# Up-projections by seven block products instead of eight, on tiles of 512 tokens, in two passes per layer

**Trace summary.** How to read it: one execution, slowest core, us unless ns; L and a number is a source line. 1 busy time by engine, 2 the same in 40 slices (tenths; PEclk the granted TensorE clock), 3 DMA queues, 4 the chain that set the end, 5 groups by cost and what they waited for, 6 DMA issues and landing times.

```text
span 1187.9 us, 21042 instructions
## 1 busy us (share of the span) xinstructions
PE 1149.0 (97%) x9024; PEld 1077.1 (91%) x9024; DVE 442.6 (37%) x812; ACT 413.8 (35%) x1042; POOL 7.6 (1%) x7
## 2 busy tenths in 40 slices
PE   4699999999999999999999999999999999999998
PEld 3699999999999999999999999999999999999997
DVE  3465434334343343333456323232323323232322
ACT  3454334334343343433446222232322223232322
POOL 0000000000000000000001100000000000000000
PEclk9999999999999999999999999999999999999999
DMA  8143212113121122120333001010100101010000
GB/s 277 54 167 135 81 46 72 46 46 116 45 72 46 46 78 68 62 73 2 106 126 127 34 1 54 1 54 1 54 1 15 39 1 54 1 54 1 27 1 26
DMA packets 24348, 68.52 MB, mean 58 GB/s; under 512 B 2624, under 2 KB 2752, under 8 KB 24256
## 3 DMA queue, kind: packets, MB, share of 16 engines
q1 hardware_dynamic: 19648, 51.39, 12.5%
q10 hardware_dynamic: 4608, 15.80, 3.9%
HBM read 54.59 MB, written 12.58 MB: 57 GB/s over the span
## 4 chain that ended last, share of the span: by engine, by line
PE 93%; ACT 2%; DVE 1%; issue 1%; ACTq 0%
PE h_ps L297 14%; PE h_ps L295 14%; PE h_ps L296 14%; PE acc_ps L318 8%; PE acc_ps L320 8%; PE acc_ps L327 8%; PE acc_ps L319 8%; PE acc_ps L328 8%; PE acc_ps L326 7%; PE att_ps L280 1%; ACT probs L416 1%; PE att_ps L260 1%; PE att_ps L267 1%; PE att_ps L287 1%; DVE act_tmp L599 1%
## 5 line engine op out<-in xcount | busy, mean ns | idle before, releaser
L295 PE MATMUL h_ps<-x_hi,w_hi 128*128 128x384 f32 x1024 | 346.2, 338 | 5.5 <-DVE x_lo L586 4.7
L297 PE MATMUL h_ps<-x_hi,w_lo 128*128 128x384 f32 x1024 | 345.2, 337 | 0.0
L296 PE MATMUL h_ps<-x_lo,w_hi 128*128 128x384 f32 x1024 | 344.4, 336 | 0.0
L443 ACT ACTIVATE act_tmp<-h_ps 128x384 f32<-128x384 f32 x256 | 125.9, 492 | 513.2 <-PE h_ps L297 513.1
L295 PEld LDWEIGHTS h_ps<-x_hi,w_hi 128*128 128x128 f32 x1024 | 193.3, 189 | 12.6 <-DVE x_lo L586 5.7
L296 PEld LDWEIGHTS h_ps<-x_lo,w_hi 128*128 128x128 f32 x1024 | 193.4, 189 | 4.8
L297 PEld LDWEIGHTS h_ps<-x_hi,w_lo 128*128 128x128 f32 x1024 | 193.3, 189 | 0.0
L318 PE MATMUL acc_ps<-g_hi,w_hi 128*128 128x384 f32 x512 | 179.6, 351 | 0.0
L599 DVE SCALAR_TENSOR_TENSOR act_tmp<-act_tmp,sb_sb 128x384 f32<-128x384 f32 x128 | 79.1, 618 | 256.9 <-ACT act_tmp L443 256.9
L597 DVE TENSOR_TENSOR act_tmp<-h_ps,act_tmp 128x384 f32<-128x384 f32 x128 | 71.3, 557 | 273.5 <-ACT act_tmp L443 273.5
L320 PE MATMUL acc_ps<-g_hi,w_lo 128*128 128x384 f32 x512 | 172.2, 336 | 0.0
(11 more groups left out here) (62 smaller groups left out, 698.8 us busy)
## 6 DMA issues: line engine op xcount, KB each, us to landing
qkv_sb<-qkv_in SPq DMA_DIRECT2D x93, 320.0 KB, 4.2
w_raw<-w_in ACTq DMA_DIRECT2D x28, 512.0 KB, 3.2
x_scratch<-y SPq DMA_DIRECT2D x8, 768.0 KB, 3.6
x_raw<-x_scratch SPq DMA_DIRECT2D x8, 768.0 KB, 5.9
out<-y SPq DMA_DIRECT2D x7, 768.0 KB, 4.2
w_raw<-w_in SPq DMA_DIRECT2D x2, 512.0 KB, 7.3
qkv_sb<-w_in ACTq DMA_DIRECT2D x2, 512.0 KB, 7.0
out<-y SPq DMA_DIRECT2D x3, 256.0 KB, 2.0
```

The lines of the kernel that those rows point to most:

```text
L295: pe.matmul(h, wh, x_hi[:, k], start=(i == 0), stop=False, skip_group_check=True)
L296: pe.matmul(h, wh, x_lo[:, k], start=False, stop=False, skip_group_check=True)
L297: mm = pe.matmul(h, wl, x_hi[:, k], start=False, stop=(i == KD - 1), skip_group_check=True)
L443: nc.scalar.activation(act_tmp[:, m % 2], h_ps[:, m % 2, 0:TILE], ACT.Tanh if second(T0) else ACT.Relu).then_inc(act_done, 1)
```

**Timings so far.**

| what | value |
|---|---|
| time, median of 3 runs | 1188.28 us (1187.81 to 1188.57) |
| time of the profiled execution, and its span | 1189.67 us, 1187.9 us |
| TensorE, matmuls busy | 1149.0 us (97%), 9024 matmuls |
| TensorE, weight loads busy | 1077.1 us (91%), 9024 loads |
| VectorE busy | 442.6 us (37%) |
| ScalarE busy | 413.8 us (35%) |
| GpSimd busy | 7.6 us (1%) |
| granted TensorE clock | 0.999 of full speed |
| chain of waits that ended last | TensorE 93% of the span |

**Task.**

```python
a = softmax(scale * q_c @ k_full.T)          # 32 queries, 64 keys; 4 x 8 x 24 chunks, head size 64
out[:, :, c] = a @ v_full
x = out.transpose(0, 2, 1, 3).reshape(3072, 512)
h = x @ w_in                                 # (3072, 512) @ (512, 2048)
r = np.maximum(h, 0.0)
g = s * (r * r) + b
x = g @ w_out                                # (3072, 2048) @ (2048, 512)
h = x @ w_in2
g = h - np.tanh(h)
return g @ w_out2
```

**Patch.**

- Tiles have 512 tokens (6 of them). Each layer runs in two passes over halves of F; a half has four rounds ("duets") of 256 of F. A round's up-projection is a product of 2 x 2 blocks, done by Strassen's algorithm in Winograd's form: seven products of 256 columns, each over two slices of 128 of the contraction, three matmuls each.
- The sums of blocks of weights and of x that this needs are made by GpSimd; ScalarE and VectorE split them into hi and lo. x has seven split operands per tile and not four slices.
- `h_ps` has two banks; products are added up in them, and VectorE and ScalarE make the four blocks of h from copies and sums (`s1`, `u2`, `u3`).
- The down-projection has 512 columns everywhere (8 items of 3 matmuls per round) and runs one round behind, woven between the seven products.
- Partial sums of the first pass of each layer and the attention's output are stored in DRAM, and loaded again in the second pass. The weights of the next pass are prepared during the last tile of a pass.
- Attention is done in four quads per tile, within the first pass.

```diff
-TILE = 384
+TILE = 512
+HALF = TILE // 2
 TILES = TOKENS // TILE
 KD = D // P
-M = F // P
 G = TILE // P
-CHUNKS = P // CHUNK
+PASSES = 4
+DUETS = F // 2 // (2 * P)
+N_PASS = TILES * DUETS
+N_ALL = PASSES * N_PASS
+W_ALL = PASSES * DUETS
...
+ORDER = (1, 6, 2, 7, 5, 4, 3)
+BANK_A = (1, 2, 5, 3)
+OPENS = (1, 5, 6)
+W_SLOT = {1: 0, 2: 1, 4: 2, 7: 3, 5: 4, 6: 5, 3: 6}
+X_SLOT = {prod: i for i, prod in enumerate(ORDER)}
...
+UP_ITEMS = {0: 1, 1: 6, 3: 2, 5: 7, 7: 5, 9: 4, 11: 3}
+DOWN_ITEMS = {2: 0, 4: 1, 6: 2, 8: 3, 10: 4, 12: 5, 13: 6, 14: 7}
...
+X_HI_AT = {2: (1,), 7: (6, 2), 10: (7, 5), 12: (4,), 14: (3,)}
+DRAIN_AT = {0: 6, 1: 9, 2: 13}
...
+        def up_bank(n, prod):
+            return h_ps[:, n % 2 if prod in BANK_A else 1 - n % 2, 0:HALF]
...
+            def up(n, prod):
+                r, g, i = n % DUETS, n // DUETS, X_SLOT[prod]
+                if tile_of(n) == 0 and prod == 1:
+                    pe.wait_ge(in_ready, weights_of(n) + 1)
+                if r == 0:
+                    pe.wait_ge(x_ready, 7 * g + i + 1)
+                if prod == 1:
+                    wait(pe, c21_added, n)
+                    if n == 0:
+                        pe.wait_ge(context_copied, 1)
+                elif prod == 6:
+                    wait(pe, c12_added, n)
+                elif prod == 2:
+                    pe.wait_ge(s1_copied, n + 1)
+                elif prod == 7:
+                    pe.wait_ge(u2_added, n + 1)
+                elif prod == 5:
+                    pe.wait_ge(c11_taken, n + 1)
+                elif prod == 4:
+                    pe.wait_ge(u3_added, n + 1)
+                else:
+                    pe.wait_ge(c22_added, n + 1)
+                h = up_bank(n, prod)
+                for k in range(2):
+                    cols = slice(k * P, (k + 1) * P)
+                    wh, wl = (w[:, r, W_SLOT[prod], cols] for w in (up_hi, up_lo))
+                    xh, xl = x_hi[:, i, k], x_lo[:, i, k]
+                    pe.matmul(h, wh, xh, start=(k == 0 and prod in OPENS), stop=False, skip_group_check=True)
+                    pe.matmul(h, wh, xl, start=False, stop=False, skip_group_check=True)
+                    mm = pe.matmul(h, wl, xh, start=False, stop=(k == 1), skip_group_check=True)
+                mm.then_inc(up_ready[prod], 1)
+            def down(n, i):
+                r, g, j, f = n % DUETS, n // DUETS, i // 2, 1 - i % 2
+                if tile_of(n) == 0 and i == 0:
+                    pe.wait_ge(out_ready, weights_of(n) + 1)
+                if j == 0:
+                    pe.wait_ge(g_ready[f], n + 1)
+                if r == 0 and f == 1:
+                    wait(pe, acc_drained[j], g)
+                acc = acc_ps[:, j, :]
+                first, last = r == 0 and f == 1, r == DUETS - 1 and f == 0
+                gh, gl = g_hi[:, n % 2, f], g_lo[:, n % 2, f]
+                wh, wl = down_hi[:, r, f], down_lo[:, r, f]
+                cols = slice(j * P, (j + 1) * P)
+                if not second(n):
+                    pe.matmul(acc, wh[:, cols], gh, start=first, stop=False, skip_group_check=True)
+                    pe.matmul(acc, wh[:, cols], gl, start=False, stop=False, skip_group_check=True)
+                    mm = pe.matmul(acc, wl[:, cols], gh, start=False, stop=last, skip_group_check=True)
+                else:
+                    pe.matmul(acc, gh[:, cols], wh, start=first, stop=False, skip_group_check=True)
+                    pe.matmul(acc, gh[:, cols], wl, start=False, stop=False, skip_group_check=True)
+                    mm = pe.matmul(acc, gl[:, cols], wh, start=False, stop=last, skip_group_check=True)
+                if i == 7:
                     mm.then_inc(down_done, 1)
+                elif last:
+                    mm.then_inc(acc_ready[j], 1)
...
+            for n in range(N_ALL):
+                A = attended(n)
+                for i in range(ITEMS):
+                    if i in UP_ITEMS:
+                        up(n, UP_ITEMS[i])
+                    elif n > 0:
+                        down(n - 1, DOWN_ITEMS[i])
+                    if A is not None:
...
+            def x_sums(g):
+                if g < TILES:
+                    pool.wait_ge(context_copied, QUADS * (g + 1))
+                else:
+                    pool.wait_ge(x_loaded, 16 * (g - TILES + 1))
+                wait(pool, x_ready, 7 * g)
+                nc.gpsimd.tensor_tensor(x_sum[:, 0], x_block(0, 1), x_block(0, 0), ALU.subtract).then_inc(x_summed, 1)
+                pool.wait_ge(x_summed, 4 * g + 1)
+                nc.gpsimd.tensor_tensor(x_sum[:, 1], x_block(1, 1), x_sum[:, 0], ALU.subtract).then_inc(x_summed, 1)
+                pool.wait_ge(x_summed, 4 * g + 2)
+                nc.gpsimd.tensor_tensor(x_sum[:, 2], x_block(1, 0), x_sum[:, 1], ALU.subtract).then_inc(x_summed, 1)
+                if 0 < g < TILES:
+                    pool.wait_ge(x_stored, 16 * (g + 1))
+                nc.gpsimd.tensor_tensor(x_third(g), x_block(1, 1), x_block(0, 1), ALU.subtract).then_inc(x_summed, 1)
...
+            def in_los(w):
+                lo, hi = up_lo[:, w % DUETS], up_hi[:, w % DUETS]
+                pool.wait_ge(in_hi_ready, 2 * w + 1)
+                nc.gpsimd.tensor_tensor(lo[:, 0:4], in_raw[:], hi[:, 0:4], ALU.subtract)
+                pool.wait_ge(in_hi_ready, 2 * w + 2)
+                nc.gpsimd.tensor_tensor(lo[:, 4:7], in_sum[:], hi[:, 4:7], ALU.subtract).then_inc(in_ready, 1)
...
+            def x_his(g, prod):
+                i = X_SLOT[prod]
+                src, sums = x_source(g, prod)
+                if sums:
+                    act.wait_ge(x_summed, 4 * g + sums)
+                elif g < TILES:
+                    act.wait_ge(context_copied, QUADS * g + (2 if prod == 1 else 4))
+                else:
+                    act.wait_ge(x_loaded, 16 * (g - TILES + 1))
+                wait(act, up_ready[prod], DUETS * g)
+                nc.scalar.activation(x_hi[:, i], src, ACT.Copy).then_inc(x_hi_ready, 1)
+            def snapshot(n):
+                act.wait_ge(up_ready[1], n + 1)
+                wait(act, c21_added, n)
+                nc.scalar.activation(s1[:], up_bank(n, 1), ACT.Copy).then_inc(s1_copied, 1)
+            def act_c11(n):
+                act.wait_ge(up_ready[2], n + 1)
+                wait(act, g_ready[0], n - 1)
+                if second(n):
+                    nc.scalar.activation(th[:, n % 2, 0, 0:HALF], up_bank(n, 2), ACT.Tanh).then_inc(c11_act, 1)
+                else:
+                    nc.scalar.activation(t_sb[:, n % 2, 0, 0:HALF], up_bank(n, 2), ACT.Relu).then_inc(c11_taken, 1)
+            def act_c2(n):
+                act.wait_ge(c22_added, n + 1)
+                act.wait_ge(c21_added, n + 1)
+                t = t_sb[:, n % 2, 1]
+                if second(n):
+                    nc.scalar.activation(th[:, n % 2, 1], t, ACT.Tanh).then_inc(act_done[1], 1)
+                else:
+                    nc.scalar.activation(t, t, ACT.Relu).then_inc(act_done[1], 1)
+            def act_c12(n):
+                act.wait_ge(c12_added, n + 1)
+                t = t_sb[:, n % 2, 0, HALF:TILE]
+                if second(n):
+                    nc.scalar.activation(th[:, n % 2, 0, HALF:TILE], t, ACT.Tanh).then_inc(act_done[0], 1)
+                else:
+                    nc.scalar.activation(t, t, ACT.Relu).then_inc(act_done[0], 1)
+            def g_his(n, f):
+                act.wait_ge(value_ready[f], n + 1)
+                wait(act, down_done, n - 1)
+                if second(n):
+                    ins = nc.scalar.activation(g_hi[:, n % 2, f], t_sb[:, n % 2, f], ACT.Copy)
+                else:
+                    ins = nc.scalar.activation(g_hi[:, n % 2, f], t_sb[:, n % 2, f], ACT.Identity, bias=b_ap)
+                ins.then_inc(g_hi_ready[f], 1)
+            def drain(g, j):
+                act.wait_ge(acc_ready[j], g + 1)
+                wait(act, y_stored, 16 * g)
+                nc.scalar.activation(y[:, j], acc_ps[:, j], ACT.Copy).then_inc(acc_drained[j], 1)
...
+            for n in range(N_ALL):
+                g, r, A = n // DUETS, n % DUETS, attended(n)
+                for i in range(ITEMS):
+                    if i == 1:
+                        if n > 0:
+                            g_his(n - 1, 0)
+                        snapshot(n)
+                    if i == 4:
+                        act_c11(n)
+                    if i == 11:
+                        act_c2(n)
+                    if i == 13:
+                        g_his(n, 1)
+                        act_c12(n)
...
+                    if r == 0 and g > 0 and (g - 1) // TILES % 2 == 0:
+                        if i == DRAIN_AT[0]:
+                            drain(g - 1, 0)
+                        if i == DRAIN_AT[2]:
+                            drain(g - 1, 2)
+                    if i == 8 and in_prep(n) is not None:
+                        in_his(in_prep(n))
```

(155 more changed lines are left out.)

683 lines of the change are left out of this document (289 added, 394 removed).

**Outcome.** Run time went up by 4.5%.

The changed kernel takes 1241.46 us (median of 4 runs, 1241.16 to 1243.11) against 1188.42 us before (4 runs): ratio 1.0448, 95% interval 1.043 to 1.0466. It is 53 us slower.

The account below looks back on a forecast made before the run. The prediction took TensorE to bound the kernel (1149 of 1187.9 us busy). Its terms, 1188 - 62 + 18 + 5 + 44, gave 1193 us, 8 in 10 between 1158 and 1240.

Parts of the forecast that it names:

- What TensorE saves: The layers' matmuls on TensorE: 1076 us before, 1014 us after, so the change removes 62 us.
- Start and tail: Start: attention, x sums, next weights and an uncovered first round, 18 us more; tail: eight down items, larger store, 5 us.
- The chain from product 4 through activation, value and split to the copy of product 1 in the next round: In each round: takes 5.6 us while TensorE has 5.6 us of other work, so no slack.
- The borders between tiles and the other rounds: At 23 borders, x splits and drains cost 1 to 2.5 us each, 37 us; other rounds some 7 us.
- The way to the other side: Rival: engines' queues absorb splits and drains, only start and tail are paid, ending at 1155 us; chance of faster 0.44.

**Why the prediction was wrong.**

I forecast 1193 us, about level, with 1158 to 1240 as the range. Measured were 1241.46 us against 1188.42, a ratio of 1.045. The main cause is the work that the change puts on GpSimd (busy 302 us instead of 8): with the sums of x and the remainders of the weights moved from GpSimd to VectorE the kernel took 1191.7 us, so 50 of the 53 us came back. While GpSimd works, VectorE's operations with both inputs in SBUF stand still, and at the three exchanges of weights between passes GpSimd's own queue holds up ScalarE as well; both are links of a chain without slack, so TensorE waits too. Most of the loss, 58 us, falls in the 15 rounds around these exchanges, and for them the forecast had no term. (A round is one set of seven products with the down-projection of the round before; there are 96, four to a tile and 24 to a pass.)

- **What TensorE saves: right.** I put 62 us for seven products instead of eight at 0.12 us per matmul of 256 columns. The matmuls of the layers take 1010.9 us instead of 1067.6, 56.7 us less, and the start-to-start time was 0.12 us. An eighth product of the same size added 0.72 us to each quiet round.
- **Start and tail: right in size.** I put 18 and 5 us; they are 14.4 (first up-projection at 35.6 us instead of 24.1, and 3 us more loss in the first tile) and 6.6 us.
- **The chain from product 4 through activation, value and split to the copy of product 1 in the next round: right as far as it shows.** I computed 5.6 us against 5.6 us of other work on TensorE, with no slack. A quiet round takes 10.53 us, TensorE without a pause.
- **The borders between tiles and the other rounds: this step failed.** I put 44 us on them. They cost 92.0 us: 14.0 in the tiles with attention, 58.3 around the exchanges and 19.7 in the rest. The forecast counted the weights' preparation on GpSimd at the start alone; that the three later sets pass GpSimd too, beside VectorE's x splits, was in the diff. It also priced VectorE's operations at their undisturbed times (0.75 and 0.69 us for 512 columns) and put the whole loss down to the seven splits of x and the copies out of `acc_ps` in a full queue. The x splits alone do not do it: away from the exchanges a tile's last round, with its x splits, is 10.54 us long with VectorE busy 7.7 us of it, and with the weights of passes 2 to 4 left out this holds at the pass borders too (10.53 us). Without the exchanges the loss is 33.7 us, near the 44, but that is luck: a good part of it was GpSimd's sums of x in the second round of each tile, not the splits (with the sums on VectorE the rest lost 7.7 us instead of 19.7).
- **The way to the other side** was added up wrongly: 1188 - 62 + 18 + 5 is 1149 us and not 1155.

How GpSimd delays VectorE is seen in one stretch at the end of pass 3 of the changed kernel, first VectorE's timeline and then GpSimd's (start us, duration us, engine, line, operation).

```profile
942.30 0.42 DVE L754 TENSOR_TENSOR t_sb<-h_ps,s 128x256 f32<-128x256 f32 x1 [0.93 <-PE h_ps L417]
943.49 2.38 DVE L767 TENSOR_TENSOR t_sb<-t_sb,qkv_sb 128x512 f32<-128x512 f32 x1 [0.76 <-ACT qkv_sb L600]
945.80 0.41 DVE L760 TENSOR_TENSOR t_sb<-h_ps,u 128x256 f32<-128x256 f32 x1
946.57 2.08 DVE L781 TENSOR_TENSOR g_lo<-t_sb,g_hi 128x512 fp32r<-128x512 f32 x1 [0.36 <-ACT g_hi L616]
948.58 1.50 DVE L767 TENSOR_TENSOR t_sb<-t_sb,qkv_sb 128x256 f32<-128x256 f32 x1
```

```profile
941.11 2.42 POOL L514 TENSOR_TENSOR up_lo<-in_raw,up_hi 128x1024 fp32r<-128x1024 f32 x1 [1.17 <-ACT up_hi L542]
943.49 1.84 POOL L516 TENSOR_TENSOR up_lo<-in_sum,up_hi 128x768 fp32r<-128x768 f32 x1
945.29 2.82 POOL L520 TENSOR_TENSOR down_lo<-out_raw,down_hi 128x1024 fp32r<-128x1024 f32 x1
```

VectorE's value of 512 columns (h minus its tanh) starts at 943.49 with a GpSimd operation that ends at 945.33, and ends at 945.87: 2.38 us instead of 0.69. The next operation, which reads one input from PSUM (`h_ps`), takes 0.41 us under the next GpSimd operation, as always. The split behind it, with two inputs in SBUF, starts at 946.57, and ends at 948.65, again about 0.54 us behind GpSimd's end at 948.11. The value of 256 columns behind it takes 1.50 us instead of 0.41. These three steps lie in series in the chain that TensorE waits for: it stands still for 1.47 us until the split is done, and for 1.39 us more behind the second value. The whole trace says the same of VectorE's two-input operations of 512 columns in this form: 241 with both inputs in SBUF that met no GpSimd operation took at most 0.70 us; 67 that began under one took 1.2 us in the median and up to 2.83; 21 with an input in PSUM that began under one took at most 0.69.

The Trainium skill states this in "SBUF — State Buffer", section "Terms": VectorE and GpSimd share a port pair, held exclusively for a whole instruction, and the one that comes late blocks fully. The trace agrees: 0.69 us becomes 2.38 us, and VectorE ends 0.54 us behind GpSimd's instruction. The Trainium skill's "GPSIMD Engine Reference", section "1. Specifications", names VectorE instructions with two SBUF inputs as one of the cases. The trace agrees: with an input in PSUM the operation keeps its 0.41 us.

The second way is seen a round later, in the changed kernel's chain of waits (start us, us, what), in ScalarE's timeline, and at the pause of TensorE that follows.

```profile
945.33 2.78 POOL down_lo L520
948.11 1.70 POOL x_sum L492
...
957.24 1.16 POOL in_raw L509
```

```profile
958.43 1.06 ACT L542 ACTIVATE up_hi<-in_raw 128x1024 fp32r<-128x1024 f32 x1 [4.36 <-POOL in_raw L509]
...
967.96 0.55 PE L415 MATMUL h_ps<-x_hi,up_hi 128*128 128x256 f32 x1 [5.95 <-DVE t_sb L760]
```

From 943.49 to 958.40 the chain lies almost wholly on GpSimd, which makes the weights' remainders, then the sums of x, then the sums of the next weights. ScalarE stands still for 4.36 us before its weight split, because that waits for these sums; behind it in ScalarE's queue come x splits and the tanh, which starts at 962.11 though its input was complete at 958.46. Only then follow an x split and the value on VectorE, held to 2.29 and 2.83 us, and TensorE stands still for 5.95 us. So this pause is paid to both: GpSimd's queue through ScalarE, and VectorE's held operations.

The runs show the cause from several sides.

- Without the weights of passes 2 to 4 the kernel took 1191.6 us, and its rounds around the exchanges lost 4.8 us instead of 58.3.
- With only one input of the value moved to PSUM in layer 2, so that VectorE does the same number of operations and GpSimd the same work, it took 1227.2 us, and the value's longest time fell from 2.8 us to 0.69 us. In the version below that takes 1170.2 us, where GpSimd is nearly idle, the same move changed nothing (1170.95 us). So this run isolates VectorE's waiting, and 14 of the 53 us are that of the value in layer 2 alone.
- With the sums of x moved from GpSimd to VectorE it took 1209.0 us; with the weights' remainders moved and ScalarE's weight splits a little earlier, 1217.4 us; with both, 1191.7 us. A VectorE that was merely too full would have made each slower. These runs relieve VectorE's held operations and GpSimd's queue together.
- With both moved and the preparation kept out of the round of the x splits it took 1170.2 us, 1.6% faster than the kernel before. There the exchange rounds lose 10.8 us instead of 29.5. So the placing of the preparation is the second cause, about 19 us once most of GpSimd's work is gone.
- Four extra GpSimd subtractions in quiet rounds drew the sums of x behind them into the following round; these rounds grew by 1.3 to 1.6 us each, those that the sums had left fell by about 1 us, and the kernel took 1246.2 us.

The halved TensorE clock is not a cause at the exchanges. It shows there (granted 0.70 to 0.75 of full speed in the first round of each later pass, the lower of the levels of 1.2 and 2.4 GHz for parts of it, after TensorE fell idle for 5.9 to 7.1 us). With those pauses filled by 48 unused matmuls the clock was 0.85 to 1.00 and the kernel took 1243.2 us, the same as without.

What stays open: how the rest of the 53 us divides between VectorE's held operations and GpSimd's own queue. The 14.0 us in the tiles with attention (9 to 17 us in all versions) and the start's 35 us until the first up-projection were not taken apart by an experiment. For the stored partial sums no run was made; neither the quiet rounds nor TensorE's list of waits shows a loss from them.

**What to carry to other kernels.**

Before moving vector work to an idle GpSimd, look at what VectorE does meanwhile: an operation on two SBUF inputs waits for the end of the GpSimd instruction under way (0.69 us became up to 2.8 us here), and when that operation is a link in a chain that feeds TensorE, the work on the idle engine is not free. Look also at who waits for GpSimd's results in order: here ScalarE stood still for 4.4 us at an exchange, and everything behind it in its queue with it. VectorE did the same subtraction of 1024 columns in 1.22 us, where nothing held it, for GpSimd's 2.42 us, and giving it more work made the kernel 50 us faster. And when an algorithm saves matmuls, ask how often the work around them repeats: here 57 us were saved in the steady rounds and 58 lost at three exchanges, and the kernel became faster than before only once these were rearranged.

**What the runs showed of the hardware that was not expected.**

- GpSimd's operations are lengthened as well: its sums of x, of 512 columns, took 1.3 us in the median when no VectorE operation with both inputs in SBUF was under way at their start, and 1.6 us when one was.
- A stream of fp32r matmuls of 256 columns runs at 0.12 us from start to start, each with its own weight load of 128 columns whose record is 0.19 us long. The record of a load is longer than its hold on the stream.
- Filling a pause of TensorE with 5.7 us of unused matmuls raised the granted clock in that round from 0.70 to 1.00 and changed the kernel's time by less than 2 us.
